# Attention in steps of one pair of heads instead of half a pair

## The edit

The step of the pipeline becomes a whole pair: 4 steps a batch, 4 to drain. In step s TensorE computes both halves' scores of pair s, both halves' sums of pair s-1, the partial logits of pair s-3 in three matmuls of 256 columns in one bank (before: six of 128 in two banks), and then does twelve turnings: the output of pair s-2 and the exponentials of the same pair s. The second half's exponentials are turned into the bank that the first half's output was turned into, once that has been copied. probT, xT, xn and ps_xT get more buffers, ps_part is one bank for both halves, and the logits are copied once a batch.

```diff
 def pipeline(eng, step):
-    for s in range(GPB):
+    for s in range(PAIRS):
...
-            xn = [sb(f"xn{i}", [P, TPG, P]) for i in range(2)]
-            probT = sb("probT", [P, TPG, P])
-            xT = sb("xT", [P, GW])
+            xn = [[sb(f"xn{i}{u}", [P, TPG, P]) for u in range(GROUPS)] for i in range(2)]
+            probT = [sb(f"probT{u}", [P, TPG, P]) for u in range(GROUPS)]
+            xT = [sb(f"xT{i}", [P, TPG, GROUPS, P]) for i in range(2)]
-            ps_xT = ps("ps_xT", [P, GW])
-            ps_part = [ps(f"ps_part{i}", [P, P + TPG * W9]) for i in range(GROUPS)]
+            ps_xT = [ps(f"ps_xT{u}", [P, GW]) for u in range(GROUPS)]
+            ps_part = ps("ps_part", [P, GROUPS * (P + TPG * W9)])
...
 # ScalarE
-                if at := behind(b, s, 3):
-                    act.wait_ge(s_xT, n + 1)
-                    act_copy(xT[:, :], ps_xT[:, :]).then_inc(s_xTc, 1)
-                if at := behind(b, s, 1):
-                    act.wait_ge(s_pT, n + 1)
-                    act_copy(probT..., ps_pT[:, :]).then_inc(s_pTc, 1)
                 if at := behind(b, s, 0):
+                    for u in range(GROUPS):
+                        act.wait_ge(s_diff, m * GROUPS + u + 1)
+                        act.activation(prob[u][:, :, :, :], prob[u][:, :, :, :], ACT.Exp, scale=SCALE).then_inc(s_prob, 1)
+                for u in range(GROUPS):
+                    if at := behind(b, s, 2):
+                        act.wait_ge(s_xT, m * GROUPS + u + 1)
+                        act_copy(xT[j % 2][:, :, u, :], ps_xT[u][:, :].rearrange("p (t c) -> p t c", c=P)).then_inc(s_xTc, 1)
+                    if at := behind(b, s, 0):
+                        act.wait_ge(s_pT, m * GROUPS + u + 1)
+                        turned = (ps_pT, ps_xT[0])[u]
+                        act_copy(probT[u][:, :, :].rearrange("p t c -> p (t c)"), turned[:, :]).then_inc(s_pTc, 1)
...
 # VectorE
             def attend(b, s):
+                if at := behind(b, s, 0):
+                    soft(at[1], 0)
+                if (at := behind(b, s, 4)) and at[0] == PAIRS - 1:
+                    copy_logits(at[2])
+                if at := behind(b, s, 0):
+                    soft(at[1], 1)
+                if at := behind(b, s, 3):
+                    j, m, of = at
+                    if j == PAIRS - 1:
+                        dve.wait_ge(s_part, m + 1)
+                        dve.tensor_copy(part[:, :, :].rearrange("p u c -> p (u c)"), ps_part[0:TPG * W9, 0:GROUPS * P])\
+                            .then_inc(s_partc, 1)
+                if at := behind(b, s, 1):
+                    j, m, _ = at
+                    for u in range(GROUPS):
+                        norm(j, m, u)
...
 # TensorE
+            def part_logits(b, s):
+                if at := behind(b, s, 3):
+                    pe.wait_ge(s_xTc, m * GROUPS + GROUPS)
+                    for t in range(TPG):
+                        last = pe.matmul(ps_part[t * W9:(t + 1) * W9, 0:GROUPS * P], w9_sb[:, j, :],
+                                         xT[j % 2][:, t, :, :].rearrange("p u c -> p (u c)"),
+                                         start=(j == 0), stop=(j == PAIRS - 1))
+            def turn_prob(m, u):
+                pe.wait_ge(s_prob, n + 1)
+                if u == 1 and (not isinstance(m, int) or m >= 2):
+                    pe.wait_ge(s_xTc, (m - 2) * GROUPS + 1)
+                bank = (ps_pT, ps_xT[0])[u]
...
             def attend(b, s):
+                if at := behind(b, s, 0):
+                    for u in range(GROUPS):
+                        scores(at[0], b, at[1], u)
+                if at := behind(b, s, 1):
+                    for u in range(GROUPS):
+                        sums(at[0], at[2], at[1], u)
+                if s < PAIRS:
+                    part_logits(b, s)
+                if at := behind(b, s, 2):
+                    for u in range(GROUPS):
+                        turn_x(at[0], at[1], u)
+                if s >= PAIRS:
+                    part_logits(b, s)
+                if at := behind(b, s, 0):
+                    for u in range(GROUPS):
+                        turn_prob(at[1], u)
```

More of the change, by code:

```diff
@@ L26 @@
 GPB = PAIRS * GROUPS
-LAG = 5
+LAG = 4
 NPAIR = B * PAIRS
@@ L88, in pipeline @@
 def pipeline(eng, step):
-    for s in range(GPB):
+    for s in range(PAIRS):
         step(0, s)
     with eng.Fori(1, B) as b:
-        for s in range(GPB):
+        for s in range(PAIRS):
             step(b, s)
-    for s in range(GPB, GPB + LAG):
+    for s in range(PAIRS, PAIRS + LAG):
         step(B - 1, s)
 def behind(b, s, k):
-    if s >= GPB and s - k >= GPB or (isinstance(b, int) and b * GPB + s - k < 0):
+    if s >= PAIRS and s - k >= PAIRS or (isinstance(b, int) and b * PAIRS + s - k < 0):
         return None
-    return (s - k) % GPB, b * GPB + (s - k), b if s >= k else b - 1
+    return (s - k) % PAIRS, b * PAIRS + (s - k), b if s >= k else b - 1
 def build(nc, qT, kT, vW, w9, wpack, wunit, wout, out):
@@ L478, in _ @@
             sp.wait_ge(s_xst, 16 * B)
-            sp.wait_ge(s_logc, B * GROUPS)
+            sp.wait_ge(s_logc, B)
             load_unit(0)
@@ L586, in keep_x @@
                 if isinstance(b, int) and b == 0:
-                    if s == 1:
+                    if s == 0:
                         pool.memset(k_sb[3][:, :, :], 0.0).then_inc(s_zk[3], 1)
                         clear_v(3)
-                    if s == 5:
+                    if s == 2:
                         routing_constants()
[L592 to L597, removed]
+                if at := behind(b, s, 1):
+                    j, m, of = at
+                    for u in range(GROUPS):
+                        pool.wait_ge(s_xn, m * GROUPS + u + 1)
+                        order_()
+                        pool.tensor_copy(x_buf[:, spot(of, u), j * P:(j + 1) * P], xn[j % 2][u][:, :, :])\
+                            .then_inc(s_xkept, 1)
             pipeline(pool, keep_x)
-            pool.wait_ge(s_logc, B * GROUPS)
+            pool.wait_ge(s_logc, B)
             pool.memset(x_in[:, :, :], 0.0).then_inc(s_clr, 1)
@@ L1042, in _, with soft @@
             dve.memset(v_sb[1][:, 0, :, :], 0.0).then_inc(s_zv[1], 1)
[L1044 to L1049, removed]
+            def soft(m, u):
+                n = m * GROUPS + u
+                dve.wait_ge(s_score, n + 1)
+                if u == 0:
+                    edge = ps_s[u][0:CHUNK, 0, :, 0:LEFT]
+                else:
+                    edge = ps_s[u][P - CHUNK:P, TPG - 1, :, WIN - RIGHT:]
+                dve.memset(edge, MASKED).then_inc(s_edge, 1)
+                dve.wait_ge(s_edge, n + 1)
+                scores = ps_s[u][:, :, :, :]
+                dve.tensor_reduce(smax[:, u, :], scores.rearrange("p t h w -> p (t h) w"), AX.X, ALU.max)\
+                    .then_inc(s_max, 1)
+                dve.wait_ge(s_max, n + 1)
+                if not isinstance(m, int) or n >= GROUPS:
+                    dve.wait_ge(s_pT, n - 1)
+                dve.tensor_tensor(prob[u][:, :, :, :].rearrange("p t w h -> p t h w"), scores,
+                                  smax[:, u, :].rearrange("p (t h) -> p t h", h=2).unsqueeze(3)
+                                  .to_broadcast([P, TPG, 2, WIN]), ALU.subtract).then_inc(s_diff, 1)
@@ new lines, in norm @@
+            def norm(j, m, u):
+                n = m * GROUPS + u
+                dve.wait_ge(s_o, n + 1)
+                outs = ps_o[u][:, :, :, :]
+                dve.tensor_scalar(seps[:, u, :], outs[:, :, :, D].rearrange("p t h -> p (t h)"), 1e-9, None,
+                                  ALU.add).then_inc(s_eps, 1)
+                dve.wait_ge(s_eps, n + 1)
+                dve.reciprocal(srec[:, u, :], seps[:, u, :]).then_inc(s_rec, 1)
+                dve.wait_ge(s_rec, n + 1)
+                if not isinstance(m, int) or n >= 2 * GROUPS:
+                    dve.wait_ge(s_xT, n - 3)
+                    dve.wait_ge(s_xkept, n - 3)
+                dve.tensor_tensor(xn[j % 2][u][:, :, :].rearrange("p t (h d) -> p t h d", h=2), outs[:, :, :, 0:D],
+                                  srec[:, u, :].rearrange("p (t h) -> p t h", h=2).unsqueeze(3)
+                                  .to_broadcast([P, TPG, 2, D]), ALU.mult).then_inc(s_xn, 1)
@@ L1051, in attend, with copy_logits @@
+            def copy_logits(of):
+                dve.wait_ge(s_log, of + 1)
+                first = of * (S // P)
+                tiles = slice(first, first + S // P) if isinstance(of, int) else bass.ds(first, S // P)
+                dve.tensor_copy(logits[:, tiles, :], ps_part[:, GROUPS * P:]
+                                .rearrange("p (t e) -> p t e", e=W9)[:, :, 0:E + 1]).then_inc(s_logc, 1)
             def attend(b, s):
                 if at := behind(b, s, 0):
-                    g, n, _ = at
@@ L1054, in attend @@
[L1054 to L1086, removed]
@@ L1117, in per_block @@
```

(124 more changed lines are left out.)

18 lines of the change are left out of this document (2 added, 16 removed).

## The computation

```python
# attention: batch 4, 8 heads, 768 positions, head width 64, 8 memory keys
for c in range(S // 32):
    window = positions 32*c - 16 .. 32*c + 40, cut at both ends of the sequence
    k_full = concat(mem_k, k[window]); v_full = concat(mem_v, v[window])
    s = scale * q_c @ k_full.T
    a = exp(s - max(s)); a = a / (sum(a) + 1e-9)
    out[c] = a @ v_full
x = out, tokens by (heads * width)                     # 3072 x 512
logits = x @ w_gate; skip = x @ w_skip                 # 8 experts
y = x + gate * (relu(x @ w1[e]) @ w2[e])               # tokens with skip > 0 only
h = max(y @ w1, y @ w2, y @ w3); result = h @ w_out    # 512 -> 768 -> 512
```

## Where the time went without the edit

| what | value |
|---|---|
| time, median of 3 runs (lowest, highest) | 669.97 us (669.72, 670.67) |
| the profiled execution: its time, its span | 667.38 us, 665.6 us |
| TensorE busy, share of the span | 647.4 us, 97% |
| VectorE, ScalarE, GpSimd busy | 458.5, 319.4, 171.5 us |
| scores of a group start at (three steps running) | 60.20, 62.78, 65.26 us |
| two steps, mean between the scores at 44.77 and 85.89 us (16 steps) | 5.14 us |
| in the step from 62.78 us TensorE's phases start: scores, sums, partial logits, output turned, exponentials turned, next scores | 62.78, 63.46, 64.13, 64.45, 64.84, 65.26 us |
| VectorE, ScalarE busy from 60 to 80 us | 16.15 and 10.17 of 20 us |
| TensorE waiting for loads after its first scores | 1.4 us, once |
| DMA share and rate: 17-30, 30-45, 45-60, 60-75, 75-88 us | 0.97, 0.93, 0.94, 0.95, 0.97; 355, 331, 314, 327, 348 GB/s |
| loads of one pair: v, k, q | 780, 500, 384 KB |
| granted TensorE clock, whole span | 1.00 |

### Profiler output for the unedited kernel

The page is one execution under the profiler, slowest core; times in us unless marked ns, Lnnn a source line. Parts: engine busy times, 40 slices in busy tenths (PEclk is TensorE's granted clock), DMA queues, the critical chain, the costliest instruction groups (busy, mean ns, idle before and its releaser), DMA issues.

```text
span 665.6 us, 13067 instructions
## 1 busy us (share of the span) xinstructions
PE 647.4 (97%) x4861; PEld 542.5 (81%) x4864; DVE 458.5 (69%) x820; ACT 319.4 (48%) x504; POOL 171.5 (26%) x210
## 2 busy tenths in 40 slices
PE   4999989999999999999999999999999999999998
PEld 3778865898999999988788888888888888888886
DVE  5778868776656666796999874388889516878500
ACT  4445442566555555664465453345455424445311
POOL 7412122476677357405300012100000320000000
PEclk9999999999999999999999999999999999999999
DMA  8999995787586586603511115111111111110011
GB/s 300 355 311 338 323 357 177 259 269 277 163 270 217 162 308 222 248 2 143 194 54 42 63 64 183 41 63 63 64 34 62 64 64 64 33 64 32 0 64 63
DMA packets 32505, 101.07 MB, mean 152 GB/s; under 512 B 6012, under 2 KB 6156, under 8 KB 32336
## 3 DMA queue, kind: packets, MB, share of 16 engines
q1 hardware_dynamic: 26288, 87.12, 38.1%
q0 software_dynamic: 6176, 13.41, 5.8%
HBM read 87.11 MB, written 16.80 MB: 156 GB/s over the span
## 4 chain that ended last, share of the span: by engine, by line
PE 88%; DVE 4%; DMA 3%; issue 2%; ACT 1%; SPq 1%; POOL 0%; DVEq 0%; POOLq 0%; ACTq 0%
PE ps_c L1622 8%; PE ps_c L1624 8%; PE ps_c L1623 8%; PE ps_b L1624 5%; PE ps_b L1622 5%; PE ps_b L1623 5%; PE ps_h L1624 4%; PE ps_h L1623 4%; PE ps_h L1622 4%; PE ps_s L1492 4%; PE ps_y L1622 4%; PE ps_o L1507 4%; PE ps_y L1623 3%; PE ps_y L1624 3%; PE ps_f L1622 2%; PE ps_f L1624 2%
## 5 line engine op out<-in xcount | busy, mean ns | idle before, releaser
L1196 DVE TENSOR_TENSOR w_lo<-raw,w_hi 128x1024 fp32r<-128x1024 f32 x64 | 78.0, 1228 | 42.4 <-ACT w_hi L839 40.8
L839 ACT ACTIVATE w_hi<-raw 128x1024 fp32r<-128x1024 f32 x64 | 67.8, 1060 | 46.5 <-PE ps_y L1624 38.9
L1219 DVE TENSOR_TENSOR u_lo<-u_f,u_hi 128x1792 fp32r<-128x1792 f32 x27 | 54.7, 2025 | 45.8 <-ACT u_hi L828 45.8
L1622 PE MATMUL ps_c<-c_hi,u_lo 128*128 128x512 f32 x216 | 84.3, 390 | 0.7 <-ACT f_p L794 0.4
L1624 PE MATMUL ps_c<-c_hi,u_hi 128*128 128x512 f32 x216 | 84.1, 389 | 0.0
L1623 PE MATMUL ps_c<-c_lo,u_hi 128*128 128x512 f32 x216 | 84.0, 389 | 0.0
L1623 PE MATMUL ps_h<-x_lo,w_hi 128*128 128x256 f32 (+1 forms) x256 | 71.9, 281 | 0.0
L1624 PE MATMUL ps_h<-x_hi,w_hi 128*128 128x256 f32 (+1 forms) x256 | 71.9, 281 | 0.0
L1622 PE MATMUL ps_h<-x_hi,w_lo 128*128 128x256 f32 (+1 forms) x256 | 71.3, 279 | 0.2
L779 POOL DMA_INDIRECT out<-f_out,order x16 | 17.6, 1101 | 205.2 <-ACT f_out L794 204.6
L794 ACT ACTIVATE f_u<-ps_c 128x512 f32<-128x512 f32 x58 | 34.7, 598 | 66.7 <-PE ps_c L1624 64.4
(11 more groups left out here) (240 smaller groups left out, 1499.3 us busy)
## 6 DMA issues: line engine op xcount, KB each, us to landing
raw<-wpack SPq DMA_DIRECT2D x64, 512.0 KB, 4.6
u_f<-wunit SPq DMA_DIRECT2D x27, 512.0 KB, 3.3
v_sb<-vW SPq DMA_DIRECT2D x32, 390.0 KB, 5.0
k_sb<-kT SPq DMA_DIRECT2D x32, 250.0 KB, 5.0
q_sb<-qT SPq DMA_DIRECT2D x16, 384.0 KB, 5.7
x_dram<-x_buf SPq DMA_DIRECT2D x4, 1536.0 KB, 11.1
f_in<-x_dram SPq DMA_DIRECT2D x1, 2048.0 KB, 9.1
out<-f_out SPq DMA_DIRECT2D x8, 256.0 KB, 2.0
```

Of the source, the lines that this page charges most:

```text
L839: act.activation(w_hi[c % RING][:, :], raw[:, c % RAW, :], ACT.Copy).then_inc(s_whi, 1)
L1196: dve.tensor_tensor(w_lo[c % RING][:, :], raw[:, c % RAW, :], w_hi[c % RING][:, :].bitcast(F32), ALU.subtract).then_inc(s_wlo, 1)
L1219: dve.tensor_tensor(u_lo[n % UBUF][:, 1:8, :], u_f[n % UBUF][:, 1:8, :], u_hi[n % 2][:, :, :].bitcast(F32), ALU.subtract).then_inc(s_ulo, 1)
L1622: pe.matmul(out_, a_lo, b_hi, start=first, stop=False, skip_group_check=goes_on)
```

## A guess before measuring

It took TensorE as the bound of the attention: steps of 4.9 for 5.14 us save 3.3 us, the drain 2 us, load waits cost 1.3 us; 4 us net gives 666.0 us, range 663.2 to 669.8.

## Measured

The edit cost 0.67% of the run time.

The change made the kernel slower: 674.17 us (median of 6 runs, 673.37 to 675.08) against 669.85 us (6 runs, 668.59 to 670.69) for the kernel before on the same chip. The ratio is 1.0067, 95% interval 1.0049 to 1.0085. The forecast was 666.0 us.

What follows compares the result with a forecast made beforehand.

Steps and rivals of the forecast that it cites:

- The step that failed: Attention loads: transfers already at a share of 0.94 to 0.97, so 1.3 us taken off for waits on loads.
- the chain within a step: Attention step, from scores through exponentials to turnings: 4.9 us replaces 5.14 over fourteen pairs, 3.3 us less.
- TensorE's own work: Attention, per pair: fewer phase changes, about 0.08 us start-up each, bring TensorE's work to 4.6 or 4.7 us.
- What bounds the stretch: Attention, first 99 us of the span: TensorE is what the kernel waits for, 5.14 us per pair.
- The drain: End of the attention: about 11 us from the last pair's scores instead of 13.3, 2 us less.
- The other side: Attention: handovers stretch the chain beyond 5.3 us, fourteen pairs lose over 2 us, drain grows likewise; 673 us; slower 0.12.

Runs made afterwards that it cites:

- two versions that issued v at the same moment of the step: Changed kernel with the output turned early, 668.43 us; and that kernel with both copies of the logits' path moved from VectorE to ScalarE, 667.28 us.
- The version with the earliest last copy: Changed kernel with the output turned early and both copies of the logits' path moved from VectorE to ScalarE: 667.28 us, ratio 0.9985.
- the edited kernels: Changed kernel with later loads: k and q of pair 6 only, 673.41 us; k and q one half's scores later, 671.10 us; all sets later, 670.47 us.

## Afterwards

### Why the prediction was wrong

The main cause: in the first pass of the loop over batches TensorE ran out of instructions three times, for 4.75 us in all, because the blocks of its instructions came late beside the loads of q, k and v. With those loads cut to an eighth, the stops vanished, the pass fell from 27.5 to 21.4 us, and the last logits came at 97.5 us instead of 103.6. The kernel before, with 0.67 us of such stops, lost only 1.5 us in its pass to the same traffic. The changed kernel asks for loads at other moments: with every set of loads waiting for a later event of the same pair (the set ahead of the first stop came 2.4 us later within its step) and nothing else touched, the ratio to the kernel before fell from 1.0067 to 1.0021.

The step that failed: the prediction read the DMA share of 0.94 to 0.97 as a risk for the loads alone and set 1.3 us against its gain for waits on them. No step of the loop waited for a load; the same full queues held up the instructions instead, and the first pass lost 5.5 us to the kernel before. Contention was priced at the wrong receiver and at about a quarter of its size.

The second step that failed is the chain within a step, put at 4.9 us in place of 5.14, for a gain of 3.3 us over fourteen pairs. The trace shows 5.18 us, through exactly the links named (scores, the two halves' maxima and differences, the second half's exponential, the copy that frees the shared bank, the turnings). The mis-sized terms are on VectorE: 1.44 us for the first half against 1.25 (its difference starts 0.68 us after the maximum, 0.59 before the change) and 1.29 us for the second half against 1.2. Two steps in four are longer still, 5.36 and 5.46 us, for the logits; the mean is 5.27. Seven steps took 36.9 us against 36.0 before, in passes without a stop: the steady part lost 0.9 us where the sum had a gain.

TensorE's own work: forecast 4.6 to 4.7 us a pair, from an estimated 0.08 us of start-up per change of phase. The distances of the phases in the changed kernel, without the wait, add up to 4.73 us. Right in size, but worth nothing here: the prediction itself had the chain as the longer of the two, and TensorE waits 0.33 us at the end of each step for the copy that frees the shared bank. When TensorE turned the output right behind the scores, with its copy ahead of the exponentials, this wait was gone, but the step took 4.95 us, since the turnings then stand in two places again; with fewer stops (1.51 us) that kernel was level with the one before (ratio 0.9995).

What bounds the stretch: the prediction said TensorE. Right for the steady steps of the kernel before (between 60 and 80 us it was busy for 19.97 of 20 us), and silent on what feeds TensorE.

The drain: forecast 11 us from the last pair's scores and 2 us less than before. Measured 11.5, and 1.8 us less. Right.

The other side: the prediction's way to a slower kernel was a chain above 5.3 us with a longer drain, ending at 673 us. The time went there (674.2 us), but that is luck: the steady step was 5.18 us (5.27 in the mean) and the drain was shorter, and the stops of the first pass, which it did not have, made the loss.

The Trainium skill, on its page "Runtime: NRT & Kernel Launch", section "Instruction fetch mechanics", says that each engine's sequencer refills its instruction memory over a DMA queue of its own in 16 KiB blocks of 256 instructions, and that the cost of crossing a block is mostly hidden. The trace agrees on the blocks: packets of 16 KB on an instruction queue, one every 6 to 8 us in the first pass of the changed kernel, and 122 and 123 matmuls between the places of its three stops, each with a weight load, which with the instructions that the trace does not count fits 256. It does not agree on the hiding: beside loads that kept the DMA engines busy for a share of 1.00 (28 to 30 us) and 0.86 (30 to 32 us) one block cost 2.5 us. Its page "DMA: Bandwidth & Descriptors", section "Queues, rings and completion order", has each engine taking turns between queues packet by packet, from which I would expect little delay; what in the DMA system held the block back for 5 us is not shown by any run here and stays open. So does what passes in the 2.2 to 2.6 us between the packet and TensorE going on, and what beside the moment of issue sets the packet's delay (in two versions that issued v at the same moment of the step it ran 0.6 and 2.5 us after the scores). The version with the earliest last copy (94.5 us, 4.6 us ahead of the first trace of the kernel before) gained only 1.3 us in the medians; its traced execution was 1.7 us under its median, and the rest of the difference stays open.

### What to carry to other kernels

An idle stretch with no releaser, in the middle of a phase whose inputs are there and only in the first pass over a piece of code, was here the engine waiting for its instructions. Look for packets of the instruction queue shortly before the engine goes on (2.2 to 2.6 us here) and at what the DMA engines carry at that moment, and cut the loads once to see what is left. Here, with DMA above 90% beside a long stream of instructions, the moment at which loads are issued was a parameter of its own, and a reordering that looks local moved it. When a consumer is moved into the same step as its producer, add up the chain from the trace of neighbouring steps with some reserve: here 4.9 us foreseen became 5.2, which was more than the work it was meant to hide behind.

### What the hardware showed that was not expected

- TensorE stopped for 2.51, 0.94 and 1.30 us for want of instructions (2.22, 1.35 and 0.75 in a second trace), and only in the first pass of the loop: from 55.5 to 92 us, in passes two and three, there was no stop, and instruction blocks of 16 KB stopped coming too (none recorded between 52 and 100 us). So the passes after the first seem to have found the loop's code in place.
- By all signs the same block of instructions started to move in the 26th microsecond with small loads and in the 31st with full ones, TensorE's course up to 27.7 us being the same.
- From the packet of a block to TensorE going on it took 2.2 to 2.6 us in all 25 stops, also when the DMA share had fallen to 0.08 (the version in which k and q of one pair were held back). A block whose packet ran earlier cost nothing.
- After the stop of 2.51 us the granted clock was 0.50 from 34 to 36 us, the level of 1.2 GHz, and the step with this stop took 3.8 us more than a steady one. After the stops of 0.94 and 1.30 us, and of 1.85, 1.69 and 1.04 us in the edited kernels, it stayed at 1.00.
